# Attention, a gated feed-forward layer and routed experts in one kernel: order of the loads, of the value products and of the inverse sums

### What is the reference?

```python
def attention(q, k, v, tau):                    # 4 x 8 heads x 576 x 64
    scores = q @ k.T / 8
    keep = scores >= max(scores) - tau          # by row
    attn = where(keep, exp(scores - max(scores)), 0)
    return attn / (sum(attn) + 1e-9) @ v
x = attention(...)                              # as 2304 x 512
h = x @ w_in                                    # 512 x 2048
x = (h - tanh(h)) @ w_out                       # 2048 x 512
# each token goes to the one expert with the largest gate logit
y = gate * sigmoid(x @ w_output_gate)[expert] * (relu(x @ w1[expert]) @ w2[expert])
```

### Which lines change?

It has five parts. (a) In a group of attention TensorE does the value products of group g-2 before the transposes of group g-1. (b) The Sync engine's queue in an iteration loads values and stores the first pair before it waits for the splits that free the raw key and query buffers. (c) The sums are inverted as columns on 128 partitions before the transpose, and what was the reciprocal of 18 rows of 128 becomes a copy; the 1e-9 comes in through a second, preset column and a reduction. (d) After attention the loads of output weight pieces 2, 3 and 4 are issued before the loads of token block 1. (e) At the start the first split is divided between VectorE and GpSimd, the first score tile waits for its own half alone, and GpSimd issues the second pair's loads after the first pair's have landed.

```diff
-        rowsum = sb1("rowsum", [P, TILES * ITERS])
+        rowsum = sb1("rowsum", [P, TILES * ITERS, 2])
...
             def stores(it, more, second_next):
-                for s in range(2):
-                    if more:
+                if more:
+                    for s in range(2):
                         sp.wait_ge(winlo_ready, 2 * it + s + 1)
                         load_win(s, 2 * it + 2 + s)
-                    if second_next:
-                        sp.wait_ge(qklo_ready[s], 2 * it + 4)
-                        load_qk(s, 2 * it + 4 + s)
                 for s in range(2):
+                    if s == 1 and second_next:
+                        for r in range(2):
+                            sp.wait_ge(qklo_ready[r], 2 * it + 4)
+                            load_qk(r, 2 * it + 4 + r)
                     if s == 1 and not more:
...
-            load_x(sp, 1)
             for f in range(2, FC):
                 sp.wait_ge(woutlo_ready, f - 1)
                 sp.dma_start(wout_raw[f % 2], w_out[:, f * D:f * D + D]).then_inc(woutraw_loaded[f % 2], 16)
+                if f == 4:
+                    load_x(sp, 1)
...
+            pool.memset(rowsum[:, :, :], EPS).then_inc(step_const, 1)
...
+            pool.wait_ge(qkhi_loaded[0], QK_PARTS)
             load_qk_hi(0, 1, 0)
+            pool.wait_ge(raw_loaded[0], 32)
+            pool.tensor_tensor(klo[0][0][:, 1, :], raw[0][:, SEQ + KW:], khi[0][0][:, 1, :], ALU.subtract).then_inc(qklo_ready[0], 1)
             split_qk(0, 1, 0)
...
-                if (g, a) in ((0, 0), (NK, 1)):
+                if isinstance(it, int) and it == 0 and (g, a) == (0, 0):
+                    pe.wait_ge(first_split, 2)
+                elif (g, a) in ((0, 0), (NK, 1)) or isinstance(it, int) and it == 0 and (g, a) == (0, 1):
                     pe.wait_ge(qklo_ready[s], 2 * it + 2)
                     pe.wait_ge(qkhi_loaded[s], QK_PARTS * it + QK_PARTS)
...
                 scores(it, g, 0, b)
                 scores(it, g, 1, b)
+                if g >= 2 or not start:
+                    times_v(*before(it, g, 2), (b + g) % 2)
                 if g >= 1 or not start:
                     transposes(*before(it, g, 1), 0, (b + g + 1) % 2)
                     transposes(*before(it, g, 1), 1, (b + g + 1) % 2)
-                if g >= 2 or not start:
-                    times_v(*before(it, g, 2), (b + g) % 2)
...
-            act.activation(by_head(qst[0][0]), by_head(qst[0][0]), ACT.Copy, scale=SCALE).then_inc(q_scaled, 1)
+            for a in range(2):
+                first_q = by_head(qst[0][0])[:, a, :]
+                act.activation(first_q, first_q, ACT.Copy, scale=SCALE).then_inc(q_scaled, 1)
...
-                                         ALU.is_ge, ALU.mult, accum_out=rowsum[:, columns(n, 1)]).then_inc(prob_ready, 1)
+                                         ALU.is_ge, ALU.mult, accum_out=rowsum[:, columns(n, 1), 0]).then_inc(prob_ready, 1)
...
                 dve.wait_ge(prob_ready, TILES * it + TILES)
-                dve.tensor_scalar(sum_eps[:, 0:TILES], rowsum[:, columns(TILES * it, TILES)], EPS, None, ALU.add).then_inc(eps_ready, 1)
+                dve.sem_inc(sums_seen, 1)
+                dve.tensor_reduce(sum_eps[:, 0:TILES], rowsum[:, columns(TILES * it, TILES), :], AX.X, ALU.add).then_inc(eps_added, 1)
+                dve.wait_ge(eps_added, it + 1)
+                dve.reciprocal(sum_eps[:, 0:TILES], sum_eps[:, 0:TILES]).then_inc(eps_ready, 1)
...
                 wait(dve, rinv_stored, 64 * it)
-                dve.reciprocal(rinv[0:TILES, :], turned_sums[0:TILES, :]).then_inc(rinv_ready, 1)
+                dve.tensor_copy(rinv[0:TILES, :], turned_sums[0:TILES, :]).then_inc(rinv_ready, 1)
...
-            dve.tensor_tensor(klo[0][0][:, :, :], raw[0][:, SEQ:].rearrange("p (a n) -> p a n", n=KW),
-                              khi[0][0][:, :, :], ALU.subtract).then_inc(first_split, 1)
-            dve.wait_ge(q_scaled, 1)
+            dve.tensor_tensor(klo[0][0][:, 0, :], raw[0][:, SEQ:SEQ + KW], khi[0][0][:, 0, :], ALU.subtract).then_inc(first_split, 1)
             for a in range(2):
+                dve.wait_ge(q_scaled, a + 1)
                 dve.scalar_tensor_tensor(q_low(0, 0, a), raw[0][low_rows(a), 0:SEQ], SCALE, q_low(0, 0, a),
                                          ALU.mult, ALU.subtract).then_inc(first_split, 1)
             dve.wait_ge(first_split, 3)
-            dve.sem_inc(qklo_ready[0], 2)
+            dve.sem_inc(qklo_ready[0], 1)
```

More of the change, by code:

```diff
@@ L213, in build @@
         transposed, copied, pv_ready, out_copied, x_stored = sem("transposed"), sem("copied"), sem("pv_ready"), sem("out_copied"), sems("x_stored", 2)
-        eps_ready, rinv_ready, rinv_stored = sem("eps_ready"), sem("rinv_ready"), sem("rinv_stored")
+        sums_seen, eps_added, eps_ready, rinv_ready, rinv_stored = sem("sums_seen"), sem("eps_added"), sem("eps_ready"), sem("rinv_ready"), sem("rinv_stored")
         phase1_done = sem("phase1_done")
@@ L465, in _ @@
             load_qk_hi(0, 0, 0)
-            PHASE1_CONST = 3 + 1 + 4 + 4 + 1
+            PHASE1_CONST = 3 + 1 + 4 + 4 + 2
             pool.memset(pad_rows[:, :], 0.0).then_inc(step_const, 1)
@@ L480, in _ @@
             for h in range(2):
-                pool.wait_ge(step_const, 9 + 2 * h)
+                pool.wait_ge(step_const, 10 + 2 * h)
                 for s in range(2):
```

### Where does the old version spend its time?

One profiled execution on the slowest core, in us unless ns is written; L12 is line 12 of the kernel. 1 busy time (PEld: TensorE's weight loads), 2 busy tenths in 40 slices (PEclk: granted clock), 3 DMA queues, 4 the chain that ended last, 5 costly groups with the idle time before them and its releaser, 6 DMA issues.

```text
span 1071.3 us, 20876 instructions
## 1 busy us (share of the span) xinstructions
PE 995.7 (93%) x6545; PEld 870.1 (81%) x6546; DVE 523.6 (49%) x1129; ACT 337.3 (31%) x650; POOL 453.9 (42%) x376
## 2 busy tenths in 40 slices
PE   3969999999997999999999999998399999999994
PEld 3858888888886989899899898997388888888883
DVE  4858888888864634435335345343222223233221
ACT  3737766666640111111211211112022222222220
POOL 4877788657041101202112012003765665746640
PEclk9989999999998999999999999999699999999998
DMA  7667555673334240020020300005798887887610
GB/s 245 211 220 251 191 184 201 205 236 96 84 129 121 65 142 1 31 59 1 30 59 0 88 0 29 1 1 206 230 405 295 261 262 262 259 261 236 232 42 19
DMA packets 62701, 156.73 MB, mean 146 GB/s; under 512 B 11071, under 2 KB 23487, under 8 KB 58433
## 3 DMA queue, kind: packets, MB, share of 16 engines
q1 hardware_dynamic: 42640, 79.30, 23.7%
q0 software_dynamic: 16992, 71.33, 18.6%
q10 hardware_dynamic: 3024, 5.53, 1.7%
HBM read 139.78 MB, written 17.66 MB: 147 GB/s over the span
## 4 chain that ended last, share of the span: by engine, by line
PE 60%; DMA 13%; issue 9%; POOL 4%; DVE 3%; POOLq 3%; ACT 1%; SPq 1%; DVEq 0%; ACTq 0%
PE psum L755 18%; PE psum L763 17%; DMA w_sb<-w_experts 9%; PE psum L667 8%; PE psum L699 6%; PE psum L681 5%; POOL w_sb L588 3%; PE psum L909 3%; PE psum L889 2%; POOLq L617 1%; PE psum L824 1%; DMA rows<-w_out 1%; DMA out<-y_out,y_tok 1%; DVE prob L1120 1%; DVE negmax L1103 1%
## 5 line engine op out<-in xcount | busy, mean ns | idle before, releaser
L588 POOL TENSOR_TENSOR w_sb<-w_raw,w_sb 128x1024 f32 (+1 forms) x64 | 151.0, 2386 | 88.4 <-DMA w_sb<-w_experts 87.6
L1189 DVE TENSOR_TENSOR g<-psum,tanh 128x384 f32<-128x384 f32 x96 | 53.4, 557 | 217.2 <-ACT tanh L996 217.2
L996 ACT ACTIVATE tanh<-psum 128x384 f32<-128x384 f32 x96 | 47.2, 492 | 288.6 <-PE psum L755 288.6
L755 PE MATMUL psum<-x_hi,win_hi 128*128 128x384 f32 x384 | 132.4, 345 | 0.0
L940 ACT ACTIVATE prob<-psum,negmax 128x576 f32<-128x576 f32 x144 | 101.2, 739 | 93.6 <-DVE negmax L1103 92.1
L755 PE MATMUL psum<-x_hi,win_lo 128*128 128x384 f32 x384 | 129.2, 336 | 0.0
L755 PE MATMUL psum<-x_lo,win_hi 128*128 128x384 f32 x384 | 128.9, 336 | 0.0
L667 PE MATMUL psum<-klo,qst 128*128 128x288 f32 x320 | 102.4, 339 | 24.8 <-DVEq L1156 14.8
L1103 DVE TENSOR_REDUCE negmax<-psum 128x1 f32<-128x576 f32 x144 | 104.4, 749 | 34.3 <-PE psum L667 33.0
L889 PE MATMUL psum<-w_sb,xt_hi 128*128 x368 | 118.9, 404 | 1.6 <-DVE xt_lo L1336 1.6
L763 PE MATMUL psum<-wout_hi,g_hi 128*128 128x512 f32 x288 | 113.6, 394 | 7.0 <-DVE wout_lo L1183 6.5
(11 more groups left out here) (150 smaller groups left out, 1739.5 us busy)
## 6 DMA issues: line engine op xcount, KB each, us to landing
w_raw<-w_experts SPq DMA_DIRECT2D x64, 512.0 KB, 4.6
w_sb<-w_experts POOLq DMA_DIRECT2D x32, 1024.0 KB, 9.1
raw<-qk SPq DMA_DIRECT2D x16, 640.0 KB, 4.8
khi<-qk POOLq DMA_DIRECT2D x16, 640.0 KB, 6.0
qst<-qk POOLq DMA_DIRECT2D x16, 576.0 KB, 8.3
xr<-routed ACTq DMA_DIRECT2D x21, 257.0 KB, 4.5
raw<-q_packed SPq DMA_DIRECT2D x16, 288.0 KB, 5.8
x_t<-xpair SPq DMA_DIRECT2D x16, 288.0 KB, 2.4
```

Source lines behind the costliest of these rows:

```text
L588: pool.tensor_tensor(w_sb[:, columns(o + EW, CH)], raw_part[:, n * CH:n * CH + CH], w_sb[:, columns(o, CH)], ALU.subtract).then_inc(wlo_re ...
L755: last = pe.matmul(hps[f % 2], w[:, o:o + P], x[:, c, :], start=c == 0 and n == 0, stop=c == DC - 1 and n == 2)
```

### How long did it take before?

| | before |
|---|---|
| time, median of 3 (lowest to highest) | 1072.3 us (1069.41 to 1073.46) |
| profiled execution: its own time / its span | 1072.9 us / 1071.3 us |
| PE busy over the span | 995.7 us (93%) |
| DVE, ACT, POOL busy | 523.6, 337.3, 453.9 us |
| mean granted TensorE clock | 0.976 |

### Did it help?

Faster: a run takes 2.4% less time than it did.

| | before | changed |
|---|---|---|
| time, median (lowest to highest) | 1071.3 us (1069.41 to 1073.46), 4 runs | 1045.38 us (1044.44 to 1046.58), 4 runs |
| ratio, 95% interval | | 0.9758, 0.9735 to 0.9781 |
| span of the profiled execution | 1071.3 us | 1045.0 us |
| PE busy | 995.7 us | 991.8 us |
| mean granted TensorE clock | 0.976 | 0.984 |

The change takes 25.9 us off. The forecast was 1050 us.

A forecast was written before the change was run, and what follows sets the result against it. TensorE was taken to bound attention and the dense layer, so its stands count. 19 us for two waits with half pace, 3 for the sums and 0.5 for the start made 22.5 us, so 1050 us, between 1042 and 1060.

The forecast's parts named there:

- The wait for values: Attention, iteration 1: TensorE's 9.1 us stand for values issued late by the Sync queue goes, 11.4 us with half pace.
- The wait for an output weight piece: Early in block 0: TensorE's 5.7 us stand for a piece issued behind token loads goes, 7.6 us with half pace.
- The half pace behind a wait: TensorE after each of the two stands: products ran at half pace, and the lost 2.3 and 1.9 us come back.
- the first term: Attention, iteration 1: the wait for values and the half pace behind it come back, 11.4 us.
- the second: Early in block 0: the wait for an output weight piece and the half pace behind it come back, 7.6 us.
- The sums: VectorE's loop in attention: a copy and 18-column reciprocal cost about half the 0.95 us reciprocal; some 3 us come back.
- The order of products: Attention on TensorE: the order of transposes and value products counts as zero, since the same products run.
- The slower end that the prediction named: Attention: later transposes and copies delay ScalarE's next exponential 0.35 us in 72 groups, losing 25 us, to 1075 us; slower 0.02.
- The start: Kernel start: the earlier first tile gives 0.5 us, at most 1.5, since GpSimd's splits meet TensorE again at iteration 1.

### Why was the prediction right, and where its sum was off?

**The main cause.** The change takes 25.9 us off (1071.3 to 1045.4 us) mainly because two loads that TensorE waited for are issued earlier: the stretches of the trace that hold the two waits are 11.0 and 7.9 us shorter, 18.9 of 26.3 us between the two profiled executions. With the Sync engine's old order of loads in attention put back alone, the kernel took 1059.0 us, 13.6 us more; with the token loads of block 1 put back ahead of the output weight pieces, 1052.4 us, 7.0 us more. Third comes the new way to the inverse sums: 1052.2 us with the old one back, 6.8 us more. The order of transposes and value products, which leads the change's name, is worth 1.9 us at most (1047.2 us with the old order back, with overlapping intervals). These make more than 25.9 together: the wait for values is 2.3 us longer with the other parts in place than it was before, the last two put back together cost 6.3 us and not 8.7, and each of these differences is uncertain by 1 to 2 us (the spans of the profiled executions give 13.1, 5.6, 5.0 and 1.0 us).

**The wait for values: right.** The forecast was 9.1 us of waiting and 2.3 us of half pace in iteration 1; from the transpose of the sums ahead of that wait to the next one the trace is 11.0 us shorter. The wait was a matter of the queue's program order: the values sat behind two waits for GpSimd's splits of keys and queries that have nothing to do with them, and were issued at 59.6 us, when TensorE was about to need them; now they are issued at 40.5 us, 19 us earlier where some 15 were forecast. Undone in the changed kernel, the wait is 11.4 us long, because TensorE comes to it 1.7 us earlier and the values land 0.5 us later.

**The wait for an output weight piece: right.** The forecast was 5.7 us of waiting and 1.9 us at half pace. From the last transposed sums to the end the trace is 7.9 us shorter, and with the token loads put back ahead of the pieces the kernel took 7.0 us more (6.0 in that stretch of the trace). The third piece stood behind the token loads: with them ahead it was issued at 299.25 us and took 10.4 us to land, without them it was issued at 296.49 us and took 8.2. The large weight load beside it runs in both kernels and is not the cause by itself. The margin is small: in the changed kernel the piece is split 0.7 us before TensorE comes to it.

**The half pace behind a wait: right, and worth counting.** In the forecast it makes up about a fifth of the first term (2.3 of 11.4 us) and a quarter of the second (1.9 of 7.6). From 70 to 76 us, right behind the first wait, the granted clock of the kernel before was 0.62, and the slices of its page that hold the two waits (the third and the thirteenth) stand at 8 tenths, where the changed kernel has 9 in both. The Trainium skill ("TensorE: Matmul & The Clock Gate", Part 1: The HAM clock gate) gives two clocks, 1.2 and 2.4 GHz, with the lower one behind idleness. By that rule products after a wait take twice as long, and the trace agrees: with the Sync engine's old order put back, twenty value products took 2.40 us behind the wait and 1.24 us six microseconds later.

**The sums: the term that was mis-sized.** The forecast counted 0.95 us of reciprocal, took half of it back in each of 7 iterations, and came to 3 us. With the old sums put back the kernel took 6.8 us more (5.0 between the profiled executions). What was missed is the operation beside the reciprocal. The addition of 1e-9 on 128 x 18 elements took 0.17 us at best but 0.65 to 1.53 us in five of the six that stand in the loop over the iterations, because it lasted until GpSimd's running operation ended. The kernel before with that one operation made a reduction took 1069.5 us against 1071.5, and its reduction took 0.18 us beside a running GpSimd operation. The reciprocal itself was sized a little low: where the addition is quick, the old way to the sums makes an iteration about 0.55 us longer (34.4 against 33.8 us), and 3 us over 7 iterations is 0.43. The five iterations in the middle of attention, which are 6.6 us shorter together, so divide into 2.4 us for the additions, some 2.8 for the reciprocal and some 1.1 for the order of products. In keeping with that, from 80 to 290 us VectorE's work for the sums fell from 1.77 us an iteration (0.82 and 0.95) to 0.73 (0.19, 0.27 and 0.28), and TensorE's 9.9 us of waits for masks in attention fell to 2.0.

**The order of products: nearly right.** It was counted as zero and is 0.2 us an iteration in the traces, with the new sums and with the old ones. The slower end that the prediction named, later copies on ScalarE that push back its exponentials by 0.35 us a group, did not come. With the old order put back alone ScalarE stood idle for 86.1 us ahead of its exponentials; with the new order this is 56.5 us, and 18.0 us more stand ahead of copies that wait for the transposes. So the copies did come later, but into ScalarE's idle time, and TensorE waited 0.3 us for such a copy in all of attention.

**The start: the reason was right, and its 0.5 us are not seen.** TensorE's first product starts 2 us earlier (12.8 against 14.8 us). At the start of iteration 1 TensorE then waits 1.3 us for GpSimd's split, which did not get earlier, as was said, and it reaches the first transpose of the sums at 57.69 us instead of 58.25. But the kernel before with only the addition made a reduction, and so with the old start, reaches it at 57.56 us. So the addition alone accounts for the 0.6 us up to there, and the traces show no gain of the earlier start.

**The total.** The 22.5 us forecast came near the measured 25.9 because the two waits and the half pace behind them, 19 of the 22.5 us, were read rightly. The rest of the sum is less sure than its total looks: the sums gave more than was counted, the order something where nothing was counted, and the start nothing that can be seen where 0.5 us was.

**Open.** The start's part was not put back alone. The last forecast on the parts, that the old order and the old sums put back together would cost 8.7 us or more, missed: they cost 6.3 us. Fewer additions met GpSimd there than with the old sums alone (one against two, 0.83 us against 0.85 and 1.52), which hides the order's 0.2 us an iteration in the total. Why an iteration gains 0.55 us where VectorE's work for the sums falls by only 0.4 us (0.17 and 0.95 against 0.73) was not followed.

### What carries over to other kernels?

An engine that issues loads in program order turns each of its waits into a wait of all loads behind it: look in its own timeline for what was issued right after a long wait, and put loads whose buffers come free early ahead of it. Count for a wait of TensorE also the half pace behind it, by the same rows at both paces. When a small operation's mean is several times its minimum, look at what another engine does while it lasts, before the operation is called cheap.

### What did the runs show of the hardware?

A `tensor_scalar` of VectorE on 128 x 18 fp32 elements in SBUF, 0.17 us alone, took up to 1.53 us when it started while GpSimd was in an elementwise operation, and ended within 0.1 us of an end of a GpSimd operation; a `tensor_reduce` that writes as many elements in its place took 0.18 to 0.19 us every time. The Trainium skill ("SBUF — State Buffer", Who interferes with whom) states that a `tensor_scalar` can take the port pair that VectorE shares with GpSimd, that whichever comes second then blocks for the other's whole instruction, and that a `tensor_reduce` never contends on trn2; both halves agree with these traces. These profiles show such a wait as busy time of the blocked operation and not as idle time before it, so no list of waits names it.

VectorE's reciprocal took 0.95 us on 18 x 128 elements and 0.27 us on 128 x 18: the number of elements is the same, and the longer one has 128 of them in a partition against 18. The two also differ in where they read, PSUM and SBUF, which no run separated.
